# Another order of ScalarE's and VectorE's work inside a layer-1 step, with the attention slots moved by one step

**Trace summary.** The page is one execution under the profiler, slowest core; times in us unless marked ns, Lnnn a source line. Parts: engine busy times, 40 slices in busy tenths (PEclk is TensorE's granted clock), DMA queues, the critical chain, the costliest instruction groups (busy, mean ns, idle before and its releaser), DMA issues.

```text
span 904.7 us, 16040 instructions
## 1 busy us (share of the span) xinstructions
PE 879.2 (97%) x6520; PEld 716.2 (79%) x6520; DVE 606.8 (67%) x991; ACT 414.4 (46%) x738; POOL 0.8 (0%) x10
## 2 busy tenths in 40 slices
PE   8889999999999999999999999999999999999997
PEld 7667777787788787788888888888888888888886
DVE  8688777777767777774577775656555565656563
ACT  4545443434444334443454644544544544544543
POOL 0000000000000000000000000000000000000000
PEclk9899999999999999999999999999999999999999
DMA  7536223233212413211252400201101001000001
GB/s 221 174 116 184 84 76 135 61 90 139 79 48 75 148 55 109 83 37 33 70 211 88 166 27 7 99 0 32 74 1 70 36 1 71 36 1 0 36 1 38
DMA packets 31199, 68.10 MB, mean 75 GB/s; under 512 B 3216, under 2 KB 14736, under 8 KB 29584
## 3 DMA queue, kind: packets, MB, share of 16 engines
q1 hardware_dynamic: 30848, 66.97, 22.6%
q10 hardware_dynamic: 272, 0.05, 0.0%
HBM read 48.92 MB, written 18.09 MB: 74 GB/s over the span
## 4 chain that ended last, share of the span: by engine, by line
PE 87%; DVE 7%; ACT 2%; issue 2%; DMA 0%; SPq 0%; ACTq 0%; DVEq 0%
PE ps L463 41%; PE ps L500 40%; PE ps L317 2%; PE ps L393 1%; PE ps L346 1%; DVE h_sb L514 1%; DVE w_hl L455 1%; PE ps L378 1%; PE ps L222 1%; DVE dec_sb L282 1%; DVE g_hl L530 1%; ACT a_sb L510 1%; ACT g_hl L526 1%; DVE dec_sb L268 1%; DVE g_sb L519 1%
## 5 line engine op out<-in xcount | busy, mean ns | idle before, releaser
L463 PE MATMUL ps<-x_hl,w_hl 128*128 128x512 f32 x1728 | 427.8, 392 | 12.6 <-ACT a_sb L510 12.5
L500 PE MATMUL ps<-g_hl,w_hl 128*128 128x512 f32 x1728 | 427.6, 392 | 0.3
L463 PEld LDWEIGHTS ps<-x_hl,w_hl 128*128 128x128 f32 x1728 | 323.6, 188 | 87.4 <-issue 11.4
L500 PEld LDWEIGHTS ps<-g_hl,w_hl 128*128 128x128 f32 x1728 | 321.3, 188 | 70.0 <-issue 0.8
L526 ACT ACTIVATE g_hl<-g_sb 128x512 fp32r<-128x512 f32 x192 | 120.4, 627 | 176.2 <-DVE g_sb L519 171.8
L530 DVE TENSOR_TENSOR g_hl<-g_sb,g_hl 128x512 fp32r<-128x512 f32 x192 | 131.9, 687 | 92.7 <-ACT g_hl L526 92.6
L543 DVE TENSOR_SCALAR a_sb<-h_sb 128x512 f32<-128x512 f32 x96 | 40.9, 426 | 140.2 <-ACT h_sb L537 140.2
L537 ACT ACTIVATE h_sb<-ps,bias 128x512 f32<-128x512 f32 x96 | 66.0, 688 | 120.6 <-PE ps L463 120.6
L551 ACT ACTIVATE h_sb<-a_sb 128x512 f32<-128x512 f32 x96 | 60.7, 633 | 66.2 <-DVE a_sb L546 66.2
L514 DVE SCALAR_TENSOR_TENSOR h_sb<-a_sb 128x512 f32<-128x512 f32 x96 | 65.9, 687 | 21.9 <-ACT a_sb L510 21.9
L510 ACT ACTIVATE a_sb<-ps,bias 128x512 f32<-128x512 f32 x96 | 65.1, 678 | 32.4 <-PE ps L463 32.3
(11 more groups left out here) (57 smaller groups left out, 301.1 us busy)
## 6 DMA issues: line engine op xcount, KB each, us to landing
w_raw<-w SPq DMA_DIRECT2D x32, 384.0 KB, 3.1
raw_sb<-raw SPq DMA_DIRECT2D x24, 448.0 KB, 3.9
x_dram<-o_hl SPq DMA_DIRECT2D x6, 1536.0 KB, 5.6
x_hl<-x_dram SPq DMA_DIRECT2D x6, 1536.0 KB, 6.4
v_sb<-v_in SPq DMA_DIRECT2D x24, 256.0 KB, 3.0
raw_sb<-raw SPq DMA_DIRECT2D x24, 228.4 KB, 2.8
out<-o_hl SPq DMA_DIRECT2D x18, 256.0 KB, 2.1
x_dram<-y_sb SPq DMA_DIRECT2D x40, 96.0 KB, 2.1
```

Source lines behind the costliest of these rows:

```text
L463: mm = pe.matmul(ps[:, bank, :], w_hl[:, j, a, k * P:(k + 1) * P], x_hl[:, slot, c, k, :], start=k == 0 and i == 0, stop=k == KT - 1 and i ...
L500: mm = pe.matmul(ps[:, O_BANK + k, :], w_hl[:, j, a, DM + k * P:DM + (k + 1) * P], g_hl[:, m % 3, c, :], start=j == 0 and i == 0, stop=j = ...
```

**Old kernel.**

| | before |
|---|---|
| time, median of 3 runs (lowest to highest) | 904.45 us (904.06 to 905.91) |
| profiled execution: time, span | 906.44 us, 904.7 us |
| PE busy | 879.2 us, 97% of the span |
| DVE, ACT busy | 606.8 us (67%), 414.4 us (46%) |
| PE busy in 40 to 60, 60 to 80, 80 to 100 us | 18.20, 17.27, 17.26 us of 20 |
| PE busy in 160 to 180, 180 to 200 us | 20.00, 20.00 us of 20 |
| granted TensorE clock, 0 to 40 / 80 to 100 / 100 to 120 / 160 to 180 us | 0.93 / 0.98 / 0.93 / 1.00 |

**Reference program.**

```python
state = alpha[:, :, t, :, None] * state + np.einsum('bhd,bhe->bhde', k[:, :, t], v[:, :, t])
y[:, :, t] = np.einsum('bhd,bhde->bhe', q[:, :, t], state)
...
h = x @ w_in                                   # layer 1
g = np.where(pos, h, np.where(neg, 0.0, (h + beta) ** 2 / (4.0 * beta)))
out1 = g @ w_out
...
h = x @ w_in                                   # layer 2
g = h * np.cos(h)
out2 = g @ w_out
```

**Modification.** Within a layer-1 step ACT now splits the weight slice before its attention work, forms the high half of g ahead of the split of x and of the guards, and takes the two guards of a chunk in two steps. DVE splits the weight slice between gate and low half; the split of x comes later. From chunk 9 on every slot is one step earlier, the preparations of chunks from 10 on two steps earlier. The scores of chunk 4, which TensorE made before the first hidden product, come after it.

```diff
-STARTS = {g: 3 * (g - FIRST) - 2 if g < EASY else 3 * FIRST - 2 + 4 * (g - EASY) for g in range(FIRST, CHUNKS)}
+STARTS = {g: 3 * (g - FIRST) - 2 if g <= EASY + 1 else 3 * FIRST + 1 + 4 * (g - EASY - 1) for g in range(FIRST, CHUNKS)}
...
-SLOT_C = {s + (3 if g < EASY else 4): g for g, s in STARTS.items()}
+SLOT_C = {s + (3 if g <= EASY else 4): g for g, s in STARTS.items()}
+PREP_X = {s - (2 if g <= EASY + 1 else 3): g for g, s in STARTS.items() if g > FIRST + 1}
+PREP_P = {s - (1 if g <= EASY + 1 else 2): g for g, s in STARTS.items() if g > FIRST}
...
         def pe_mlp(pe, s, slots=None, flag=None):
             pe_h(pe, s, 0)
+            if slots is not None:
+                pe_scores(pe, FIRST)
             pe_h(pe, s, 1)
...
                 act_ramp(act, s, m)
-                if m in SPLIT_X:
-                    act_x_hi(act, s, SPLIT_X[m])
                 if evacuated(m) is not None:
                     act_evac1(act, s, evacuated(m))
-                if urgent is not None:
-                    urgent(act, m)
                 if m + EARLY_W < FT:
                     act_w_hi(act, s, m + EARLY_W)
                 if m >= STEPS - FT + 3:
                     act_w_hi(act, s, FT + m - (STEPS - FT + 3))
+                if urgent is not None:
+                    urgent(act, m)
+                act_g_hi(act, s, m)
+                if m in SPLIT_X:
+                    act_x_hi(act, s, SPLIT_X[m])
                 if later is not None:
                     later(act, m)
-                act_g_hi(act, s, m)
...
                 dve_gate(dve, s, m)
-                if m in SPLIT_X:
-                    dve_x_lo(dve, s, SPLIT_X[m])
                 if evacuated(m) is not None:
                     dve_evac1(dve, s, evacuated(m))
                 if urgent is not None:
                     urgent(dve, m)
-                dve_g_lo(dve, s, m)
                 if m + EARLY_W < FT:
                     w_lo(dve, s, m + EARLY_W)
+                dve_g_lo(dve, s, m)
                 if m >= STEPS - FT + 3:
                     w_lo(dve, s, FT + m - (STEPS - FT + 3))
+                if m in SPLIT_X:
+                    dve_x_lo(dve, s, SPLIT_X[m])
                 if later is not None:
                     later(dve, m)
...
         def act_later(act, m):
-            if m + 2 in SLOT_A:
-                for i in range(GUARDS):
-                    act_guard(act, SLOT_A[m + 2], i)
+            if m in PREP_X:
+                act_guard(act, PREP_X[m], 0)
+            if m in PREP_P and PREP_P[m] > FIRST + 1:
+                act_guard(act, PREP_P[m], 1)
...
         def dve_later(dve, m):
-            if m + 2 in SLOT_A:
-                dve_prep_x(dve, SLOT_A[m + 2])
-            if m + 1 in SLOT_A:
-                dve_prep_p(dve, SLOT_A[m + 1])
+            if m in PREP_X:
+                dve_prep_x(dve, PREP_X[m])
+            if m in PREP_P:
+                dve_prep_p(dve, PREP_P[m])
...
             pe_pick(pe, FIRST - 1)
-            pe_scores(pe, FIRST)
             pe_mlp(pe, sem, pe_slots, pe_flag)
```

**After the run.** The kernel now needs 0.87% less time.

| | before | after |
|---|---|---|
| time, median of 7 runs each (lowest to highest) | 904.43 us (902.40 to 905.91) | 896.50 us (892.86 to 899.25) |
| ratio after to before, 95% interval | | 0.9913 (0.9893 to 0.9933) |
| profiled execution: time, span | 906.44 us, 904.7 us | 897.98 us, 896.2 us |

The account below looks back on a forecast made before the run. TensorE was taken to bound the kernel, with only layer 1's waits for the ramp and clock lost behind the longest winnable. Terms 5 + 1.4 + 3.9 - 4 gave 6.3 us less, 898.2 us, range 893.5 to 902.5 us.

Parts of the forecast that it names:

- The terms of gain: Layer 1: 5 us of early waits, 1.4 us of clock and 3.9 us of waits at the evacuations were to go.
- the term of loss: Head of layer 1: moving chunk 4's scores behind the first hidden product was to cost 4 us.
- The limit: Layer 1: TensorE bounds; only its ramp waits, 10.7 us in nine, and clock lost behind the longest can be won.
- The order in the early steps: First 13 steps: earlier weight split and VectorE's filled gap bring ramps forward, winning 5 us of waits and 1.4 of clock.
- the five waits: Five of layer 1's nine ramp waits, placed in the first 13 steps; 5 us of them were to go.
- The 1.4 us of clock: Behind the 2.21 us early wait: slower clock on nine matmuls (3.21 us instead of 2.3) and small ones, to go.
- The evacuations: Later layer 1: four waits where evacuation, state update and preparation meet; slots a step earlier leave evacuation alone, minus 3.9 us.
- The head: Start of layer 1: chain follows the scores, second product 3 us later, 3.5 us gap costing perhaps 1 us of clock.
- The way it could have ended slower: Layer 1: idle head slows the clock several steps, VectorE never catches up, early waits stay: 907 us; slower had chance 0.08.

**Why the prediction came out right, and where its terms were off.**

The prediction said 898.2 us (893.5 to 902.5), faster; measured were 896.50 us. Its sum was 5 + 1.4 + 3.9 - 4 = 6.3 us of gain; the measured gain is 7.9. Every term was too small. The terms of gain made 10.3 us, and without the move of the scores the gain was 15.6; the term of loss was 4 us, and the move cost 7.4. That the two errors offset each other is luck.

The main cause of the gain is that VectorE does its weight and attention work at other moments of layer 1, so that it falls behind less and ScalarE's ramp, for which TensorE waits, comes in time. The new order inside the steps, alone, took the kernel from 904.7 to 896.1 us (-8.6). The new slots and preparations, alone, made it 5.1 us faster; both together, without the move of the scores, gave 889.1 us (-15.6). The move of the scores takes 7.4 us of that away again.

- **The limit.** It said TensorE bounds the kernel and only its waits for the ramp in layer 1 can be won. TensorE's idle time ahead of the hidden products went from 12.6 us to 7.4. Right, but incomplete: besides those waits, the weight loads waited for the ramp (9.1 us in 13 places between 100 and 400 us), which shows as hidden products of 2.33 us instead of 2.20, an estimated 1.7 us in all, and not as an idle TensorE. With the new slots alone this fell to 0.7 us in one place.
- **The order in the early steps.** It forecast 6.4 us (5 of waits, 1.4 of clock). The order alone brought 8.6 us; between the ramps of steps 2 and 14 it won 9.6, of which 2.0 were given back by ramp 83. (One of the five waits that were counted to the first 13 steps, 0.78 us, stands before the product of step 16.) Its account named two causes, ScalarE's weight split moved out of the way and VectorE's weight work put into its gap. The first, alone, is worth nothing: with ScalarE's order alone the kernel took 903.7 us, ratio 0.9995 (0.9981 to 1.0010), and VectorE still stood 1.66 us idle in the mask step. With VectorE's order added the gap was 0.79 us and the early waits fell from 6.7 to 1.1 us. The 1.4 us of clock are not shown. Before, a hidden product of 3.21 us stood behind the longest wait of 2.21 us and the granted clock was 0.93 in 100 to 120 us; with the order alone the clock was 1.00 from 40 to 160 us. But it was 1.00 there too, and the product took 2.32 us, in two kernels that kept the wait: with the scores moved alone (2.20 us) and with ScalarE's order alone (2.08 us). So the slow stretch may as well be one of that profiled execution.
- **The evacuations.** It said that once the slots are a step earlier the evacuation is alone and 3.9 us go. The waits did go (TensorE's idle time in 128 to 400 us fell from 4.3 to 0.3 us), and the steps from 14 on won 7.4 us with slots and preparations alone, 8.1 us on top of the new order. But the reason it gave, that the evacuation stands alone, is the step that failed, as two of the kernels show. With the order alone and the old slots, the four waits at the evacuations were gone already; seven of 0.59 us stood elsewhere, 4.1 us in all, in the step behind a state update with the second preparation. And with the evacuation still a step away from the state update, and only the preparations (with ScalarE's guards of the same chunk) put one step later, beside mask and state update, the kernel took 901.4 us, 12.3 us more than with them in their new place and 5.3 us more than with the order alone. The backlog of one VectorE step is carried into the next: then the evacuation comes late, and TensorE's first output product of the tile waits for it (4.6 us in four places). So it was the moved preparations that made the shift pay, by keeping the step behind the state update, and with it the evacuation, on time. Whether the slots had to move at all was not run.
- **The head.** It forecast that mask, k's copy, guards and ramp of the first step would follow the scores, with the second product 3 us later and a gap of 3.5 us. Measured: 46.28 us instead of 43.34, and a gap of 3.60. The mechanism was right and the term mis-sized: 4 us forecast, 7.4 us measured when the scores were put back into the changed kernel, 5.1 us when the move was made alone in the kernel before. The clock is what was taken too low, at 1 us: in both profiled kernels with the gap (the changed one, and the one with the scores moved alone), ten microseconds at a granted clock of 0.50 to 0.51 come with it, and in them two hidden products take 4.16 to 4.18 us each instead of about 2.3, 3.7 us more for those two. Over all launches the median of the mean granted clock was 0.991 with the change and 0.996 with the scores put back, which makes about 4.5 us of clock (0.005 of 893 us), an estimate. The Trainium skill (TensorE: Matmul & The Clock Gate, "What's actually happening") says that the array's clock has two rates, 1.2 and 2.4 GHz, set by how busy the array has lately been. By that rule, the trace agrees: TensorE was busy 0.68 us of 3 ahead of the fall.
- **Whom to relieve.** TensorE's idle time ended by ScalarE's ramp in 12.5 of 12.6 us before, yet ScalarE was itself waiting for VectorE. The Trainium skill (Perfetto Trace Analysis, "Optimization Strategies") advises to work on the engines that block the critical path when the matmul engine is idle for others. The runs agree if the path is followed one engine further back: ScalarE's order alone won 0.2 us, with VectorE's it won 8.6.
- **The way it could have ended slower.** It named an idle head with several slow steps and a VectorE that never catches up. The first half happened. The second did not: between the ramps of steps 2 and 14 the changed kernel is only 1.0 us slower than with the scores put back, because the new order had given VectorE room.

What stays open: what VectorE's order alone is worth; which of the two preparations has to stay away from which neighbour, and what part their guards have; and what the early preparations would be worth with the old slots.

**What to carry to other kernels.**

Where helpers run in program order, add up a helper's work over neighbouring steps, for a heavy item that gets a step of its own wins nothing behind an overloaded one (12.3 us here), and fill its gaps with work that is due anyway (ScalarE's order alone won 0.2 us, with VectorE's 8.6). The engine that the profile names as the releaser may only pass a delay on: ask what it waited for itself. Leave work that starts a chain on other engines ahead of the long product that can hide the chain: 1.0 us of scores behind the first product cost 5 to 7 us.

**What the hardware showed beyond that.**

- Where TensorE's slow clock falls varies between executions whose programs are the same or nearly so up to there. The kernel before was at a granted clock of 0.50 in 35 to 41 us and the changed one at 0.52 in 35 to 42; with the scores put back, and with the scores moved alone, it was 1.00 in 35 to 42 us. Behind an early wait of 2.1 to 2.2 us the next product took 3.21 us in one kernel and 2.32 in two others. In the six kernels with the scores ahead of the first product, the second product started anywhere from 41.03 to 43.42 us. Profiled heads can therefore be compared only to about 2 us; the medians bear the verdicts.
- The changed kernel's times spread over 6.4 us (892.86 to 899.25), those with the scores put back over 2.2 us (888.18 to 890.42). Its mean granted clock ranged from 0.985 (899.04 us) to 0.995 (894.25 us). That the gap at the head makes the spread is not shown: the kernel with slots and preparations alone, which has no such gap there, spread over 4.65 us (897.93 to 902.58).
- A ramp that is late by so little that TensorE shows no idle time still costs: a weight load held up by 0.28 us made a group of nine matmuls 2.33 us long instead of 2.20.
